# Routing a mixture of experts: gathering rows by a slot-to-token table in place of scattering them

### Which function is being tuned?

```python
# x: (4, 576, 512), the output of attention
logits = x @ w_gate                           # (4, 576, 8)
keep = sigmoid(x @ w_local) >= 0.5
for b, s:                                     # in order of s
    e = argmax(logits[b, s]) if s == 0 or not keep[b, s] else previous e
    p = softmax(logits[b, s])
    y[b, s] = p[e] * (relu(x[b, s] @ w1[e]) @ w2[e])      # 512 -> 1024 -> 512
u = y + (y.T @ U @ V).T                       # U, V of rank 32, along the sequence
out = u + relu(u @ w_ch1) @ w_ch2             # 512 -> 2048 -> 512
```

### What does the change do?

Attention now stores its rows to DRAM (`x_dram`, a zero row in front, and room for four blocks of U behind each row). Routing computes a table that names, for each slot, its token (`idx`) and another with the probability (`prob_slot`), by products of one-hot matrices; the scans run over 576 and 160 columns. The experts gather tile i by `idx`. The first expert's weights are split during attention, one piece for each pair of heads, and experts are taken in their own order, present or not. Routing, experts and mixer share one block; loops are unrolled; the weight staging has three buffers instead of four. Before the mixer, products that nothing reads are added (`keep_running`), and its first two tiles use separate banks.

```diff
 def attention(...):
+    pre_raw = [sb(f"pre_raw{n}", [P, PIECE]) for n in range(PRE)]
-                    sp.dma_start(x_rows[:, i // PPB, :, at:at + HD], x_pair[i % 2][:, :, h, 0:HD]).then_inc(x_out[i % 2], 16)
+                    sp.dma_start(rows[0:FULL, cols].rearrange("(t p) d -> p t d", p=P), x_pair[i % 2][:, 0:END, h, 0:HD]).then_inc(x_out[i % 2], 16)
+                    sp.dma_start(rows[FULL:SEQ, cols], x_pair[i % 2][0:LAST, END, h, 0:HD]).then_inc(x_out[i % 2], 16)
...
-                if i == PAIRS - 1:
-                    sp.wait_ge(zeroed, 1)
-                    sp.dma_start(xs_dram.rearrange("(t p) w -> p t w", p=P),
-                                 zero[:, :].unsqueeze(1).to_broadcast([P, MAX_TILES, XW])).then_inc(xs_zeroed, 16)
+                load_first(i)
...
             store(PAIRS - 1)
-            sp.wait_ge(u_in, 32 * BATCH)
-            for done in x_out:
-                sp.wait_ge(done, 16 * PAIRS)
+            sp.wait_ge(table_in, 16)
...
+            def split_first(p):                                        # GpSimd
+                pool.wait_ge(pre_hi, p + 1)
+                pool.wait_ge(bias_done, 2 * NT * min(p + 2, PAIRS))
+                hi, lo = first_piece(p)
+                nc.gpsimd.tensor_tensor(lo, pre_raw[p % PRE][:, :], hi, ALU.subtract).then_inc(pre_lo, 1)
...
+            def round_first(p):                                        # ScalarE
+                act.wait_ge(pre_in[p % PRE], 16 * (p // PRE + 1))
+                nc.scalar.copy(first_piece(p)[0], pre_raw[p % PRE][:, :]).then_inc(pre_hi, 1)
...
 def routing(...):
+        nc.vector.scalar_tensor_tensor(choice[:, 0, :], z, KEEP_AT, one["not_first"], ALU.is_ge, ALU.mult).then_inc(keep_ready, 1)
...
+        step(nc.vector.tensor_tensor_scan(e_row[:, 0:SEQ], keeps[:, :], ps_fresh[0:BATCH, 0:SEQ], 0.0, ALU.mult, ALU.add), e_ready)
...
+        step(nc.vector.tensor_tensor_scan(count[:, :, :].rearrange("p e c -> p (e c)"), one["goes_on"],
+                                          owns[:, :, :].rearrange("p e c -> p (e c)"), 0.0, ALU.mult, ALU.add), count_ready)
...
+        for n in range(GROUPS):                                        # 4 groups of 5 columns
+            cols = slice(GC * n, GC * (n + 1))
+            each = [P, GC, P]
+            nc.vector.tensor_tensor(in_row[:, cols, :], one["row"].unsqueeze(1).to_broadcast(each),
+                                    row[:, cols].unsqueeze(2).to_broadcast(each), ALU.is_equal).then_inc(tok_ready, 1)
...
+        dve.wait_ge(p_step, TOK_PS)
+        nc.vector.tensor_copy(idx[:, :], ps_tok[:, 0:MAX_TILES]).then_inc(routed["idx"], 1)
...
+        for c in range(BT):                                            # TensorE, BT = 20
+            if c % GC == 0:
+                pe.wait_ge(tok_ready, c // GC + 1)
+            ins = nc.tensor.matmul(ps_tok[:, 0:TW], in_row[:, c, :], tok_in[:, c, :], start=(c == 0), stop=(c == BT - 1))
+        ins.then_inc(p_step, 1)
+        pe.wait_ge(prob_in_ready, 1)
+        for c in range(BT):
+            ins = nc.tensor.matmul(ps_prob[:, 0:TW], in_row[:, c, :].bitcast(FP), prob_in[:, c, :], start=(c == 0), stop=(c == BT - 1))
+        ins.then_inc(p_step, 1)
...
-def scatter_rows(nc, block, x_rows, slot_tok, xs_dram, xs_zeroed, scattered):
...
 def experts(...):
-    RAW = 4
+RAW = 3
...
+        def gather(i):                                                 # GpSimd
+            if i == 0:
+                pool.wait_ge(routed["idx"], 1)
...
+            nc.gpsimd.indirect_dma_start(out=xs(i), out_offset=None, in_=x_dram,
+                                         in_offset=bass.IndirectOffsetOnAxis(ap=idx[:, i:i + 1], axis=0)).then_inc(xs_in[place(i)], 16)
+        pool.sem_inc(wa_ready, 1)
+        pool.sem_inc(wb_ready, 1)
+        split(1, range(0, AHEAD))                                      # AHEAD = 6
+        for i in range(3):
+            gather(i)
+        split(1, range(AHEAD, PR))                                     # PR = 16
+        for i in range(3, EARLY + LATE):                               # 5 + 16
+            gather(i)
+        for rank in range(2, EXPERTS):
+            split(rank, range(PR))
+            if 3 <= rank < 3 + MAX_TILES - EARLY - LATE:
+                gather(EARLY + LATE + rank - 3)
...
+        for done in x_out:                                             # ScalarE
+            act.wait_ge(done, 32 * PAIRS)
+        for k in range(RAW - 1):
+            load(k)
+        for rank in range(1, EXPERTS):
+            round_rank(rank)
...
 def mixer(...):
+        def keep_running(n):                                           # TensorE
+            for j in range(n):
+                nc.tensor.matmul(ps_y[2][:, 0:P], ident, ident, start=True, stop=True)
+        keep_running(8)
         mix(0)
         mix(1)
+        keep_running(6)
         turn(0)
         turn(1)
+        keep_running(6)
```

More of the change, by code:

```diff
@@ L31 @@
 MAX_TILES = TOK // P + EXPERTS - 1
-XW = DM + 40
-HOT = DM + 1
-UCOL = HOT + BATCH
+XW = DM + BATCH * RANK
 KEEP_AT = -1.5 * 2.0 ** -23
+MORE = TOK // P - 1
+TW = MAX_TILES + 1
+FC = FF // P
+WC = DC * FF
+PM = 8
+PIECE = WC // PM
+PR = 2 * PM
+PRE = 4
+EARLY, LATE = 5, 16
+RAW = 3
+AHEAD = 6
 def later(i):
@@ L58, in nth, with attention @@
     return (2 * NT - 1) * i + 2 * t + h + 1
-def attention(nc, ctx, q, k, v, s, U, w_gates, cum_dram, x_rows, logits, ident, xs_dram, xs_zeroed):
+def attention(nc, ctx, q, k, v, s, U, w_gates, w1, w2, cum_dram, x_dram, logits, ident, tables_in, table, weights, x_out, u_in):
     def sb(name, shape, dt=FP):
@@ L114, in attention, with first_piece @@
     FULL = P * END
+    def first_piece(p):
+        at = 4 * WC + 2 * WC * (p // PM) + PIECE * (p % PM)
+        return [weights[:, at + WC * lo:at + WC * lo + PIECE] for lo in range(2)]
     with nc.Block() as block:
@@ L303, in add_logits @@
                     dve.wait_ge(parted, i + 1)
[L304 removed]
+                    nc.vector.tensor_reduce(logits[:, :, i // PPB, :], parts[:, :, :, :], AX.X, ALU.add).then_inc(l_sum, 1)
             nc.vector.memset(zeros[:, :], 0.0).then_inc(relued, 1)
@@ L443, in _, with routing, banks @@
                     turn_probs(*divmod(g - T_LAG, NT))
-def routing(nc, ctx, x_rows, logits, consts, rows_dram, slot_tok, slot_flat, tile_rank1, rank_tiles, rank_expert):
+def routing(nc, block, ctx, own, logits, one, idx, prob_slot, slot_flat, tile_rank1, rank_tiles, routed):
     def sb(name, shape, dt=FP):
-        return ctx.enter_context(nc.sbuf_tensor(name, shape, dt))
-    def bank(name):
-        return ctx.enter_context(nc.psum_tensor(name, [P, BANK], FP))
+        return own.enter_context(nc.sbuf_tensor(name, shape, dt))
+    def banks(name, n):
+        return own.enter_context(nc.psum_tensor(name, [P, n * BANK], FP))
     def sem(name):
@@ L487, in routing @@
[L487 to L494, removed]
@@ new lines, in routing @@
+    keeps = sb("keeps", [BATCH, SEQ])
+    owns = sb("owns", [P, EX, BT])
+    count = sb("count", [P, EX, BT])
+    over = sb("over", [P, EX, MORE])
+    more = sb("more", [P, EX])
+    end = sb("end", [P, EX])
+    first = sb("first", [P, EX])
+    slot1 = sb("slot1", [P, BT])
+    slot = sb("slot", [P, BT], I32)
+    row_i = sb("row_i", [P, BT], I32)
+    row = sb("row", [P, BT])
+    tile_at = sb("tile_at", [P, BT])
+    in_tile = sb("in_tile", [P, BT, TW])
+    tok_in = sb("tok_in", [P, BT, TW], FR)
@@ new lines, in routing, with _, step @@
+    count_ready, tok_ready, prob_in_ready = sem("count_ready"), sem("tok_ready"), sem("prob_in_ready")
+    p_step = sem("p_step")
+    KEEP_PS, FRESH_PS, E_PS, SUMS_PS, TOK_PS, PROB_PS = range(1, 7)
+    GROUPS = 4
+    GC = BT // GROUPS
+    @block.vector
+    def _(dve):
+        done = [0]
+        def step(ins, ready=None):
+            done[0] += 1
+            ins.then_inc(v_step, 1)
+            dve.wait_ge(v_step, done[0])
+            if ready is not None:
+                dve.sem_inc(ready, 1)
+        L = logits[:, :, :, :].rearrange("p t b g -> p (t b) g")
+        E = L[:, :, 0:EX]
+        z = L[:, :, EX]
+        wide = [P, BT, EX]
+        index = one["expert_index"].unsqueeze(1).to_broadcast(wide)
+        by_expert = [P, EX, BT]
+        nc.vector.memset(e_row[:, SEQ:PAD], -1.0)
+        nc.vector.scalar_tensor_tensor(choice[:, 0, :], z, KEEP_AT, one["not_first"], ALU.is_ge, ALU.mult).then_inc(keep_ready, 1)
+        step(nc.vector.tensor_reduce(top[:, :], E, AX.X, ALU.max))
+        step(nc.vector.tensor_tensor(below[:, :, :], E, top[:, :].unsqueeze(2).to_broadcast(wide), ALU.is_lt))
+        step(nc.vector.scalar_tensor_tensor(below[:, :, :], below[:, :, :], float(EX), index, ALU.mult, ALU.add))
+        step(nc.vector.tensor_reduce(choice[:, 1, :], below[:, :, :], AX.X, ALU.min))
+        dve.wait_ge(keep_ready, 1)
+        step(nc.vector.scalar_tensor_tensor(choice[:, 1, :], choice[:, 0, :], 0.5, choice[:, 1, :], ALU.is_lt, ALU.mult), choice_ready)
```

(258 more changed lines are left out.)

427 lines of the change are left out of this document (161 added, 266 removed).

### What does the profiler show before the change?

One profiled execution on the slowest core, in us unless ns is written; L12 is line 12 of the kernel. 1 busy time (PEld: TensorE's weight loads), 2 busy tenths in 40 slices (PEclk: granted clock), 3 DMA queues, 4 the chain that ended last, 5 costly groups with the idle time before them and its releaser, 6 DMA issues.

```text
span 1083.5 us, 17451 instructions
## 1 busy us (share of the span) xinstructions
PE 986.3 (91%) x5578; PEld 775.4 (72%) x5579; DVE 455.3 (42%) x1148; ACT 317.6 (29%) x798; POOL 341.8 (32%) x493
## 2 busy tenths in 40 slices
PE   5999999992119999999999996999999999999998
PEld 3666666661017888888888875988888888888887
DVE  5667667664425454444554443531212112212111
ACT  3667776760132231221310003621111111111110
POOL 4866566520464674563730003430001001000000
PEclk9999999995559999999999997999999999999999
DMA  6655555462584564454621336010002002001001
GB/s 157 145 129 130 126 122 133 116 236 76 184 289 122 169 198 137 137 167 126 195 89 46 131 109 212 1 40 19 1 1 78 1 1 78 1 1 39 1 1 39
DMA packets 125009, 107.85 MB, mean 100 GB/s; under 512 B 85694, under 2 KB 85990, under 8 KB 124942
## 3 DMA queue, kind: packets, MB, share of 16 engines
q1 hardware_dynamic: 103598, 63.62, 20.4%
q10 hardware_dynamic: 18432, 33.56, 10.6%
q0 software_dynamic: 2912, 9.81, 2.8%
HBM read 78.19 MB, written 23.52 MB: 94 GB/s over the span
## 4 chain that ended last, share of the span: by engine, by line
PE 68%; POOL 2%; DMA 1%; DVE 1%; issue 1%; ACT 0%; POOLq 0%
PE ps_hm L1225 19%; PE ps_ym L1241 14%; PE ps_h L923 13%; PE ps_y L938 13%; PE ps_z L1241 4%; PE ps_t L959 2%; POOL xs_dram L635 2%; PE ps_z L944 2%; PE ps_x L907 1%; PE ps_ut L1211 1%; DMA xs_dram<-x_rows,slot_tok 0%; PE ps_u L1202 0%; DMA xs<-xs_dram 0%; DMA x<-ys_dram,slot_flat 0%; DVE x L1107 0%
## 5 line engine op out<-in xcount | busy, mean ns | idle before, releaser
L1125 DVE SCALAR_TENSOR_TENSOR hT_lo<-ps_hm,hT_hi 128x512 fp32r<-128x512 f32 (+1 forms) x80 | 51.1, 638 | 254.6 <-ACT hT_hi L1180 254.6
L1180 ACT ACTIVATE hT_hi<-ps_hm 128x512 fp32r<-128x512 f32 (+1 forms) x80 | 44.4, 556 | 299.8 <-PE ps_hm L1225 299.7
L1225 PE MATMUL ps_hm<-uT_hi,wa_hi 128*128 128x512 f32 (+1 forms) x320 | 120.7, 377 | 1.5 <-DVE uT_lo L1099 1.4
L1225 PE MATMUL ps_hm<-uT_hi,wa_lo 128*128 128x512 f32 (+1 forms) x320 | 119.8, 374 | 0.0
L1225 PE MATMUL ps_hm<-uT_lo,wa_hi 128*128 128x512 f32 (+1 forms) x320 | 119.5, 374 | 0.0
L1047 POOL DMA_INDIRECT x<-ys_dram,slot_flat x18 | 17.2, 956 | 294.1 <-DMA out_y<-x 184.7
L923 PE MATMUL ps_h<-xwa_hi,xT_hi 128*128 x200 | 90.6, 453 | 4.3 <-issue 4.3
L736 POOL TENSOR_TENSOR xwa_lo<-xw_raw,xwa_hi 128x512 fp32r<-128x512 f32 x56 | 71.4, 1290 | 57.5 <-ACT xwa_hi L777 57.2
L1241 PE MATMUL ps_ym<-wb_lo,hT_hi 128*128 128x512 f32 x224 | 87.8, 392 | 0.0
L1241 PE MATMUL ps_ym<-wb_hi,hT_hi 128*128 128x512 f32 x224 | 87.5, 391 | 0.0
L1241 PE MATMUL ps_ym<-wb_hi,hT_lo 128*128 128x512 f32 x224 | 87.5, 391 | 0.0
(11 more groups left out here) (195 smaller groups left out, 1884.7 us busy)
## 6 DMA issues: line engine op xcount, KB each, us to landing
xw_raw<-in_w ACTq DMA_DIRECT2D x128, 256.0 KB, 3.1
cum_bc<-cum_dram SPq DMA_DIRECT2D x32, 288.0 KB, 3.8
xs_dram<-zero SPq DMA_DIRECT2D x1, 6900.0 KB, 22.5
xs<-xs_dram SPq DMA_DIRECT2D x25, 276.0 KB, 4.1
ys_dram<-ys SPq DMA_DIRECT2D x25, 256.0 KB, 2.4
x_rows<-x_pair SPq DMA_DIRECT2D x32, 160.0 KB, 2.8
out_y<-x SPq DMA_DIRECT2D x18, 256.0 KB, 2.1
q_raw<-in_q SPq DMA_DIRECT2D x32, 128.0 KB, 2.8
```

The lines of the kernel that those rows point to most:

```text
L1125: nc.vector.scalar_tensor_tensor(hT_lo[g % RING][:, 0:w], ps_h[g % 2][:, 0:w], 0.0, hT_hi[g % RING][:, 0:w], ALU.max, ALU.subtract).then_i ...
L1180: nc.scalar.activation(hT_hi[g % RING][:, 0:w], ps_h[g % 2][:, 0:w], ACT.Relu).then_inc(h_hi_done, 1)
L1225: ins = nc.tensor.matmul(ps_h[g % 2][:, 0:w], wp[:, c, P * m:P * (m + 1)], up[:, c, 0:w], start=(j == 0), stop=(j == len(products) - 1))
```

### What were the times without the change?

| what | us |
|---|---|
| median of 3 runs (lowest, highest) | 1084.3 (1083.26, 1085.1) |
| the profiled execution | 1085.34 |
| its span | 1083.5 |
| TensorE busy, share of the span | 986.3 (91%) |
| VectorE, ScalarE, GpSimd busy | 455.3, 317.6, 341.8 |
| TensorE busy between 30 and 230 | 197.44 of 200 |
| TensorE busy between 250 and 325 | 13.7 of 75, at a granted clock of 0.50 to 0.52 |
| TensorE busy between 345 and 640 | 295 of 295 |
| TensorE busy between 640 and 680 | 29.4 of 40 |
| attention's first load issued | at 3.72 |
| a VectorE step over 128x160 in routing | 0.32 to 0.35 |
| a subtraction of one weight piece on GpSimd | 1.29 |
| a rounding of one weight piece on ScalarE | 0.62 |
| ScalarE, GpSimd busy between 30 and 230 | 140.3, 124.9 of 200 |

### What did the forecast say?

Where the change acts, TensorE was taken to wait for a chain, 75 us with next to no product; expert tiles and mixer were otherwise bound by TensorE. Sum: 1084 - 40 - 3 - 2 + 2 = 1041 us, 8 in 10 between 1029 and 1055.

### Faster or slower?

Slower: a run takes 4.0% more time than it did.

The changed kernel takes 1128.36 us (median of 4, 1125.9 to 1129.13) against 1084.7 us: the ratio is 1.0398, with a 95% interval of 1.0376 to 1.0421. The prediction was 1041 us, faster.

The account below looks back on a forecast made before the run.

Parts of the forecast that it names:

- Attention's extra copies on ScalarE and subtractions on GpSimd fall into idle time and cost perhaps 2 us: In attention: the added copies and subtractions fall into idle time of ScalarE and GpSimd and give back perhaps 2 us.
- From the logits to the first expert product 40 us less: Between attention and experts: a shorter routing chain brings the first expert product near 281 us, 40 us earlier.
- the probability products that stand ahead of the first tile's transposes: In TensorE's queue before the first expert tile: twenty full fp32 products, forty passes at half clock, take 9 us.
- Attention starts 3 us earlier, without the kernel's leading block: At the kernel's start: without the leading block, attention starts about 3 us earlier.
- 2 us from a warmer handover to the mixer, expert tiles unchanged: Between experts and mixer: two banks and a warm clock give about 2 us; expert tiles and mixer otherwise stay.
- The way to a slower kernel: weights that come too late with three staging buffers: In the experts: 7 us stalls at each of seven experts end near 1090 us; slower by over 0.2%: 0.04.
- the 43 us that were forecast: Over the whole kernel: the forecast gain, from 1084 to 1041 us.

### Why was the prediction wrong?

The main cause of the slower kernel is one wait. In attention, ScalarE rounds a piece of the first expert's weights in each pair of heads, and the load of that piece stood in SyncE's queue behind a load of v that is held until the pair before has ended. ScalarE stood still for 90.9 us in 15 waits for a piece, attention grew by 80.9 us (317.66 against 236.72 us from its first product to the logits), and this ate all that the rest of the change gained. With the piece loaded one pair earlier and nothing else altered, the kernel took 1045.03 us, 3.8% less than before the change, where the change as made took 1128.36; with the loads, roundings and subtractions of the pieces alone put into the old kernel, that one took 1169.91 us in place of 1085.54.

The prediction point by point:

- *Attention's extra copies on ScalarE and subtractions on GpSimd fall into idle time and cost perhaps 2 us.* This is the step that failed, by 79 us. As to the work it was right: with the load one pair earlier, attention takes 236.74 us with the copies and 236.72 without. But ScalarE's idle share (140.3 of 200 us busy) says that there is room for a copy, not that its input is there when its turn comes. What failed is the overlap that it took for granted, and the kernel's code showed the order: `load_first(i)` behind `load_v(i + 1)` in one queue, and `round_first` in pair i. The load of v starts when the last product with the old v has ended, in the fourth row tile of that very pair, the place where ScalarE has its rounding; it cost 80.9/14 = 5.8 us in each of the 14 pairs in which ScalarE stood behind it.
- *From the logits to the first expert product 40 us less.* Right: 35.97 us in the changed kernel, 34.79 with the piece in time, after 74.67 before, so 38.7 and 39.9 less. The largest part held too: the probability products that stand ahead of the first tile's transposes take 8.56 us at half clock (9 were forecast).
- *Attention starts 3 us earlier, without the kernel's leading block.* Right: the first product starts at 6.63 to 6.69 in place of 9.42.
- *2 us from a warmer handover to the mixer, expert tiles unchanged.* Wrong by 6 us, which does not change the outcome. From the end of the last expert product to the mixer's first product into its outputs it is 722.07 - 704.02 = 18.05 us and was 674.86 - 655.47 = 19.39: 1.3 gained; up to the end of the kernel it is 423.2 us and was 428.0, 4.8 gained. But the experts, from their first product to the end of their last, take 343.7 us and took 334.7: 9.0 lost. Of these, 3.0 are the first two groups of 24 products (8.55 and 7.41 us, at a granted clock of 0.65 and 0.77, after 7.21 and 5.73 at 0.78 and 1.00). An expert tile takes 13.44 us between two starts of its second product, and took 13.20; over 24 tiles that is an estimated 5.8 us. Why a tile is 0.24 us longer stays open; it is as long from 648.79 to 662.23, when ScalarE and GpSimd do nothing, so their work isn't why.
- *The way to a slower kernel: weights that come too late with three staging buffers.* It did not happen: between 345 and 640 us TensorE is busy in 291.6 of 295 us, between 500 and 640 in all of it, and its list of waits has none for an expert's weights. The kernel got slower in another place.

The sum with the measured terms, for the change as made: 78.2 later at the logits, 38.7 less to the first product, 4.2 more behind it: 43.7 us on the span, 1083.5 to 1127.2. With the piece in time: 2.8 and 39.9 less, 3.8 more, 38.9 us less, 1083.5 to 1044.6. Those are the 43 us that were forecast, less 4: the copies cost 2 less than forecast, and what lies behind the first expert product 6 more.

That ScalarE does not go round a waiting instruction is told by the trace: in one pair of heads the turned probabilities were ready at 137.0 us and their copy came at 141.21, behind the rounding of the late piece at 140.59. The Trainium skill, page "TensorE: Matmul & The Clock Gate", section "Architectural detail: the array is 16× 32×32, not 1× 128×128", calls ScalarE's queue strict FIFO; the trace agrees.

### What carries over to other kernels?

Work that "falls into idle time" of an engine on the critical path is free only if its input is there when the engine's order reaches it: find the place of its load in the queue that issues it, and what the load ahead of it waits for, and put prefetched data at least one period ahead of its use. Give such a copy, if it must wait, to an engine that comes to it later: with the same order of loads the kernel took 1043.65 us when GpSimd waited for the piece and ScalarE did not. An idle share in a profile never shows this; the time of issue in the timeline does.

### What did the runs show of the hardware that was not expected?

The waits cost more than TensorE's idle time. From its first product to the logits TensorE did the same 2072 instructions in the changed kernel and in the one that loads the piece one pair earlier, idle for 317.65 - 263.29 = 54.4 us with the late piece and 236.67 - 229.51 = 7.2 with the piece in time; the busy time grew too, from 229.5 to 263.3 us. So 47.2 us of the 81 are idle and 33.8 us slower products. The end of one wait of 3.2 us, in the changed kernel:

```profile
121.11 0.70 PE L471 MATMUL ps_v<-pT,v_raw 128*64 128x128 f32 x4 [3.18 <-issue]
```

and the stretches around and behind it (start:end length, then busy time of TensorE, its weight loads, VectorE, ScalarE and GpSimd, TensorE's granted clock, DMA share, GB/s):

```profile
120.30:122.00 1.70, 0.89 (x6) 0.71 (x6) 0.00 (x0) 1.70 (x5) 1.47 (x3) 0.56 0.00 0
122.00:123.60 1.60, 1.60 (x8) 1.14 (x6) 0.30 (x1) 1.60 (x6) 0.74 (x1) 0.50 0.02 5
123.60:125.40 1.80, 1.80 (x13) 1.23 (x12) 0.88 (x7) 1.25 (x4) 0.38 (x2) 0.50 0.66 152
125.40:127.10 1.70, 1.70 (x9) 1.65 (x8) 0.46 (x2) 0.27 (x1) 0.94 (x3) 0.50 0.56 126
127.10:129.00 1.90, 1.90 (x21) 1.33 (x19) 0.60 (x3) 1.81 (x6) 0.07 (x1) 0.94 0.68 154
129.00:131.00 2.00, 2.00 (x17) 1.16 (x14) 0.91 (x5) 1.20 (x6) 1.46 (x4) 1.00 0.73 162
```

After the 3.2 us in which TensorE waited, the clock stands at 0.50, which is 1.2 of 2.4 GHz, until about 127 us, although TensorE is busy; over all of attention the granted clock is 0.87 with the late piece and 1.00 with the piece in time. So 47.2 us more of idle time cost 81 us here, 1.7 times as much. The Trainium skill, page "TensorE: Matmul & The Clock Gate", section "What's actually happening", has the clock low after idleness and full after sustained work; behind these waits the trace agrees, with 0.50 behind the wait shown and 1.00 from 129 us on. Not everywhere: over the products for the table and the probabilities, ahead of the first expert product, TensorE was busy without a gap for 13 us, and the clock stayed at 0.50, so by the profile's busy time the page's sentence does not hold there, and the measurement decides:

```profile
344.81:357.81 13.00, 13.00 (x61) 13.00 (x62) 4.98 (x17) 0.00 (x0) 5.56 (x5) 0.50 0.32 98
```

What sets these products apart from attention's was not tried.
